# Convolution taps through ScalarE's DMA queue, and the band table with its heads innermost

**Profiler page.** The page is one execution under the profiler, slowest core; times in us unless marked ns, Lnnn a source line. Parts: engine busy times, 40 slices in busy tenths (PEclk is TensorE's granted clock), DMA queues, the critical chain, the costliest instruction groups (busy, mean ns, idle before and its releaser), DMA issues.

```text
span 1184.8 us, 22143 instructions
## 1 busy us (share of the span) xinstructions
PE 1157.4 (98%) x7708; PEld 1134.3 (96%) x7708; DVE 735.5 (62%) x2058; ACT 625.7 (53%) x1687; POOL 425.7 (36%) x543
## 2 busy tenths in 40 slices
PE   6899999999999999999999999999999999999998
PEld 5799999999999999999999999999999999999998
DVE  4465565777664577655557676655556677766664
ACT  5444544444565666444445566544445565656554
POOL 0033352343354345333332454512123355432331
PEclk9899999999999999999999999999999999999999
DMA  8757442333445432234324232222222333232220
GB/s 295 229 176 229 159 142 76 98 110 112 141 152 189 141 102 77 91 105 126 123 63 134 92 122 88 76 77 78 78 75 94 93 96 108 93 99 75 91 71 31
DMA packets 85717, 136.45 MB, mean 115 GB/s; under 512 B 11207, under 2 KB 55443, under 8 KB 85594
## 3 DMA queue, kind: packets, MB, share of 16 engines
q1 hardware_dynamic: 77990, 116.04, 31.4%
q0 software_dynamic: 7616, 18.99, 5.0%
HBM read 79.73 MB, written 57.71 MB: 116 GB/s over the span
## 4 chain that ended last, share of the span: by engine, by line
PE 93%; DVE 3%; DMA 2%; ACT 1%; issue 1%; SPq 1%; DVEq 0%; ACTq 0%
PE bank L825 21%; PE bank L826 10%; PE bank L806 8%; PE bank L813 8%; PE bank L814 8%; PE bank L807 8%; PE bank L810 7%; PE bank L829 4%; PE bank L924 3%; PE bank L941 3%; PE bank L887 3%; PE bank L859 2%; PE bank L828 2%; PE bank L907 2%; PE bank L846 1%; PE bank L867 1%
## 5 line engine op out<-in xcount | busy, mean ns | idle before, releaser
L1210 DVE SCALAR_TENSOR_TENSOR ht<-bank,ht 128x384 fp32r<-128x384 f32 x528 | 294.1, 557 | 381.2 <-ACT ht L1018 375.6
L1018 ACT ACTIVATE ht<-bank 128x384 fp32r<-128x384 f32 x528 | 259.7, 492 | 492.1 <-PE bank L814 491.7
L825 PE MATMUL bank<-w,ht 128*128 128x384 f32 x1320 | 424.9, 371 | 0.5 <-DVE ub L1218 0.2
L826 PE MATMUL bank<-w,ht 128*128 128x192 f32 x1320 | 331.5, 251 | 0.0
L1465 POOL TENSOR_TENSOR ub<-ub,tmp 128x576 f32<-128x576 f32 x87 | 124.5, 1431 | 415.6 <-DVE ub L1218 279.4
L825 PEld LDWEIGHTS bank<-w,ht 128*128 128x128 f32 x1320 | 248.6, 188 | 3.4 <-issue 0.7
L826 PEld LDWEIGHTS bank<-w,ht 128*128 128x128 f32 x1320 | 251.5, 191 | 0.0
L806 PE MATMUL bank<-uth,w1h 128*128 128x384 f32 x528 | 189.8, 359 | 0.0
L810 PE MATMUL bank<-utl,w1h 128*128 128x384 f32 x528 | 178.3, 338 | 2.4 <-DVE utl L1235 2.4
L813 PE MATMUL bank<-uts,w1s 128*128 128x384 f32 x528 | 179.3, 340 | 1.3 <-DVE uts L1243 1.3
L807 PE MATMUL bank<-uth,w1l 128*128 128x384 f32 x528 | 179.2, 339 | 0.0
(11 more groups left out here) (116 smaller groups left out, 1738.2 us busy)
## 6 DMA issues: line engine op xcount, KB each, us to landing
ub<-x_two SPq DMA_DIRECT2D x44, 288.0 KB, 3.1
mix<-mixed SPq DMA_DIRECT2D x44, 288.0 KB, 3.3
out<-ub SPq DMA_DIRECT2D x43, 288.0 KB
xin<-in_x SPq DMA_DIRECT2D x12, 864.0 KB, 6.7
x_conv<-xin SPq DMA_DIRECT2D x12, 756.0 KB
f1t<-f_copy SPq DMA_DIRECT2D x44, 198.0 KB, 2.5
vch<-v_split SPq DMA_DIRECT2D x42, 192.0 KB, 2.8
mixed<-rowk SPq DMA_DIRECT2D x88, 74.2 KB
```

The lines of the kernel that those rows point to most:

```text
L825: e.matmul(dn[t][:, 0:2 * D], hh, w2[ph][:, m, :], start=(m == 0), stop=False)
L826: mm = e.matmul(dn[t][:, 0:D], hl, w2[ph][:, m, 0:D], start=False, stop=False)
L1018: e.activation(hth[q % 4], up[q % 3][:, 0:TOK], ACT.Relu).then_inc(act_h, 1)
L1210: e.scalar_tensor_tensor(htl[q % 4], up[q % 3][:, 0:TOK], 0.0, hth[q % 4].bitcast(F32), ALU.max, ALU.subtract).then_inc(dve_l, 1)
```

**Old kernel.**

| | before |
|---|---|
| median of 3 executions | 1185.04 us (1184.85 to 1185.75) |
| the profiled execution: time, span | 1186.59 us, 1184.8 us |
| TensorE (PE) busy | 1157.4 us, 98% of the span |
| VectorE (DVE) busy | 735.5 us, 62% |
| ScalarE (ACT) busy | 625.7 us, 53% |
| GpSimd (POOL) busy | 425.7 us, 36% |
| share of TensorE in the chain that ended last | 93% |
| DMA | 136.45 MB, 115 GB/s in the mean, 85717 packets, 11207 of them under 512 B |

**Reference program.**

```python
# 1: causal convolution of 7 taps, one set of taps for each of 8 heads of 24 channels
w = np.exp(weight - weight.max(-1, keepdims=True))      # weight: 8 x 7
w = w / (w.sum(-1, keepdims=True) + 1e-9)
x_pad = np.concatenate([np.zeros((B, 6, D)), x], axis=1)
x_unf = x_pad[:, idx, :].reshape(B, S, K, H, group)     # idx = s + k
x = np.einsum('hk,bskhg->bshg', w, x_unf).reshape(B, S, D)
# 2: a mix over the tokens by a low-rank product, then a two-layer MLP
u = x + (x.transpose(0, 2, 1) @ U @ V).transpose(0, 2, 1)
x = u + np.maximum(u @ w_ch1, 0) @ w_ch2
# 3: real part of a 2-D Fourier transform, a norm, and a second MLP
u = x + np.real(np.fft.fft(np.fft.fft(x, axis=1), axis=2))
un = (u - u.mean(-1, keepdims=True)) / np.sqrt(u.var(-1, keepdims=True) + 1e-6)
out = u + np.maximum(un @ moe2_w_ch1, 0) @ moe2_w_ch2
```

**Patch.** The two DMAs that write the taps and load the band leave the sync engine's stream and are issued by ScalarE, right after its Exp. The sync engine issues the rows of piece 1 and what follows without waiting for them. The tap row, its copy in HBM and the band have the head as the innermost dimension: a partition of the band is one run of 122 x 8 values (3904 B) in place of eight runs of 122 (488 B each), and the stationary operand of a matmul takes every eighth float32 of it.

```diff
-    taps = hbm("taps", (H, QW))
+    taps = hbm("taps", (QW, H))
-        band = sb("band", [128, H, CT], F32)
+        band = sb("band", [128, CT, H], F32)
-        with nc.sbuf_tensor("tap_row", [1, H, QW], F32) as tap_row:
+        with nc.sbuf_tensor("tap_row", [1, QW, H], F32) as tap_row:
...
             first_rows(0)
-            e.wait_ge(taps_set, 1)
-            e.dma_start(taps.rearrange("(o h) q -> o (h q)", o=1), tap_row[:].rearrange("p h q -> p (h q)")).then_inc(taps_out, 16)
-            e.wait_ge(taps_out, 16)
-            e.dma_start(band[:], bass.AP(taps.tensor, 0, [[1, 128], [QW, H], [1, CT]])).then_inc(band_in, 16)
             first_rows(1)
...
                     mm = e.matmul(o[0:CT, 0:w * 2 * HD].rearrange("p (t c) -> p t c", c=2 * HD)[:, :, h * HD:(h + 1) * HD],
-                                  band[:, 2 * k + h, :], src[:, :, (2 * k + h) * HD:(2 * k + h + 1) * HD],
+                                  band[:, :, 2 * k + h], src[:, :, (2 * k + h) * HD:(2 * k + h + 1) * HD],
                                   start=True, stop=True, skip_group_check=True)
...
             e.activation(cw[:], cw[:], ACT.Exp).then_inc(cw_ready, 1)
+            e.wait_ge(taps_set, 1)
+            e.dma_start(taps.rearrange("(o q) h -> o (q h)", o=1), tap_row[:].rearrange("p q h -> p (q h)")).then_inc(taps_out, 16)
+            e.wait_ge(taps_out, 16)
+            e.dma_start(band[:], bass.AP(taps.tensor, 0, [[H, 128], [H, CT], [1, H]])).then_inc(band_in, 16)
...
-            e.tensor_tensor(tap_row[:, :, N1 - K:N1], cw[:, :, ::-1], wb(0), ALU.mult).then_inc(taps_set, 1)
+            e.tensor_tensor(tap_row[:, N1 - K:N1, :].rearrange("p k h -> p h k"), cw[:, :, ::-1], wb(0), ALU.mult).then_inc(taps_set, 1)
```

**After the run.** New time over old: 1.0119, so slower.

The changed kernel takes 1199.49 us (median; 1198.11 to 1200.82) against 1185.39 us before on the same chip (1184.85 to 1186.48): ratio 1.0119, 95% interval 1.0103 to 1.0135. It is 14.1 us slower. The profiled executions have spans of 1184.8 and 1198.7 us.

What follows compares the result with a forecast made beforehand. TensorE was taken to bound the kernel from block 0's start on. That start 1.6 us earlier, plus some 2 us from the vanished gap and low clock, was summed to -3.5 us: 1181.5 us, range 1178 to 1188.

Steps and rivals of the forecast that it cites:

- Where the kernel is bound: TensorE bounds the kernel once block 0 has begun and hardly waits after; block 0's first matmul, at 42.5 us, counts.
- The strided weight reads should stay hidden: Band's weight loads: 185 ns each, matmul records every 182 ns, loads overlap matmuls; nothing was counted for the stride.
- The strongest rival: Eightfold stride makes weight loads outlast matmuls: 50 ns on each of 256 records, 13 us, about 1195 us; slower overall 0.20.
- The band's landing: Sharing the DMA engines with the rows, taps and band land 3 us later, 9.85 to about 13 us.
- The lesser rival: Band starved by the row stream lands at 17 us or later; block 0 starts at 45, about 1187; slower overall 0.20.
- The earlier rows: Row loads stream on from about 2 us without pausing from 3.6 to 6.2; stores gain up to 4 us.
- The pause and the low clock: TensorE's gap of about 4.7 us before block 0 vanishes, with most of the low clock behind it, worth some 2 us.

**Why the prediction was wrong.**

Predicted were 1181.5 us (1178 to 1188), a gain of 3.5; measured were 1199.49, a loss of 14.1. The main cause is that a stationary operand read with a stride of 32 B loads more slowly than its matmuls run: with that layout alone the kernel lost 8.3 us.

- **Where the kernel is bound.** That TensorE bounds the kernel from block 0 on, and that its start in block 0 passes through to the end, held: with the DMAs moved and the layout kept, block 0's second layer began 8.4 us later and the span was 8.8 us longer.
- **"The strided weight reads should stay hidden": this step failed, and it is the main cause.** The argument was that a weight load takes 185 ns, the records follow each other every 182 ns, and loads overlap matmuls, so nothing was counted. But a load as long as the spacing leaves no proof of slack, and nothing was put down for what the stride does to the load. With each float32 in another 16 B, the load takes 325 ns and the matmul records come every 228 ns, whether they have 216 or 192 columns (before: 182 and 164). The 160 records in the MLP stage cost 8.35 us of TensorE, which has nothing to hide them behind. With the layout changed and the DMAs left on the sync queue, the kernel took 1193.73 us against 1185.39: 8.3 of the 14.1 us. The strongest rival named, 50 ns on each record (13 us), had the right mechanism and nearly the right size, 46 ns on a record of 216 columns and 64 on one of 192; but 96 of the 256 records run ahead of block 0, where part of their cost fell into TensorE's pause.
- **The step in the stride.** Weight loads took 185 ns with adjacent values, 191 with a stride of 8 B, 320 with 16 B and 325 with 32 B; the times were 1185.4 us at 8 B (no difference) and 1191.5 at 16 B. The Trainium skill (SBUF — State Buffer, The DMA port swizzle, the note on SBUF "cachelines") says that full bandwidth needs at least two accesses to one 16-byte line, and that each crossing to a new line is penalised; for the stationary operand these runs agree, with 191 ns at two values to a line and 320 at one. The same note calls a stride of up to four float32 free; measured, it was not: 320 ns. The measurement decides.
- **The band's landing: a second term that was too small.** Taps and band were put 3 us later, at about 13 us; they were 6.0 later, at 15.9. The taps took 4.4 us in place of 2.2, and the band 7.8 in place of 4.1, of which the first 3 passed before any of its packets moved. The cause is meeting the rows: when the sync engine held its rows until the band was in, the same two DMAs on ScalarE's queue took 2.0 and 3.5 us, and the time fell to 1193.9 us. The lesser rival, a band starved by the rows, landing at 17 us or later with block 0's first matmul at 45, nearly came true: 15.9 us, and the first matmul at 47.4.
- **The earlier rows.** They did stream on from 2 us, and it bought nothing. The convolution from the band's landing to piece 3's last copy was put at 17.9 us, as before; with the slower loads it took 20.3 (15.9 to 36.2), so the reload of `ub`, which waits for the last stores, was issued 3.9 us later than before (42.3 against 38.4), not earlier. And the start of block 0 then hangs on TensorE itself: its last convolution matmuls ran up to 47.4 us, and block 0 followed with no pause. Predicted was a TensorE free at 40.8.
- **The pause and the low clock.** The 4.7 us pause ahead of block 0 and the clock of 0.66 behind it did vanish, as predicted. That is why the start was only 3.5 us later, although TensorE began its convolution 6.0 us later and finished it 9.7 us later (47.4 against 37.7).
- **Why the two halves do not add up.** Alone they cost 8.3 us (layout) and 9.7 us (queue), together 14.1, which is 3.9 less than their sum. The layout that slows the loads also helps the moved DMA: with the queue moved and the layout kept, the band came in 1024 short runs, took 15.6 us and landed at 23.8; with both changed it came in 128 long ones, took 7.8 us and landed at 15.9. Block 0's second layer began 8.4 us late in the one and 3.5 in the other.

Together: the layout costs 8.3 us by itself, and moving the DMAs adds 5.8 on top of it (14.1 less 8.3). Of the profiled span's 13.9 us, 8.35 are weight loads in the MLP stage, 3.5 the later start, and 1.7 a low clock near 490 us.

**What to carry to other kernels.**

For an operand like this one, keep the stationary values adjacent, or at least two to every 16 B: a layout that makes one DMA neater is paid again at each weight load, here 256 times. A weight load as long as its matmul's spacing has no known slack; look for a shape in which the matmul is shorter before counting on it. A short transfer that everything waits for should not meet a long queue of bulk rows, on whatever queue it is issued; if it must, few long runs suffer less (7.8 us for 128 runs) than many short ones (15.6 us for 1024), with the same 488 KB in both.

**What the hardware showed that was not expected.**

- The stationary read has a step and hardly a slope: a weight load takes 185 ns with adjacent values, 191 at a stride of 8 B, 320 at 16 B, 325 at 32 B, for 122 float32 columns.
- Two DMA queues shared the engines by numbers of packets: with the DMAs moved and the layout kept, 987 packets of the band went through against 1009 of the rows and what follows them, from 12 to 22 us. In the changed kernel the band's first packet moved only some 3 us after its issue, with rows ahead of it; with the rows held back it was within 1 us.
- Near 490 us TensorE pauses for about 1.6 us in every one of these kernels. In three of the eight traces (the changed kernel, the layout alone on the sync queue, and the changed kernel with the rows held until the taps were written) some 3.4 us at half clock follow it; in the five others none do. What decides was not tried. The low clock does not come with the slow weight loads alone: two kernels whose loads are as slow (320 ns with the heads innermost by four, 325 with the rows held until the band was in) were spared.
